# Token numbers of an expert's list from 12 products with four moving columns, added in pairs by VectorE

### Which function is being tuned?

```python
def _moe2_ref(x, w_gate, w1, w2):          # N, D, E, F = 1536, 512, 8, 1024
    cap = N // E                           # 192
    logits = x @ w_gate
    order = np.argsort(-logits.flatten())
    assigned = -np.ones(N, dtype=np.int64)
    counts = np.zeros(E, dtype=np.int64)
    for idx in order:
        tok, e = (int(idx) // E, int(idx) % E)
        if assigned[tok] >= 0 or counts[e] >= cap:
            continue
        assigned[tok] = e
        counts[e] += 1
        ...
    for e in range(E):
        mask = assigned == e
        h = np.maximum(x[mask] @ w1[e], 0.0)
        out[mask] = h @ w2[e]
```

### What was edited?

The 24 products of a list (12 tiles times two parts, two moving columns each) become 12 products with four moving columns: both parts lie side by side, and the accumulator has four columns. The two parts of a number are added by VectorE, which reduces pairs of columns where it only cast them before. Nothing else is changed.

```diff
--- before.py
+++ after.py
@@ -1339,7 +1339,9 @@
                 V.tensor_tensor(ids[:, :, :, 0], tokid[:], ids[:, :, :, 1], ALU.subtract).then_inc(s_list, 1)
                 yield
                 dve.wait_ge(s_ids, k + 1)
-                V.tensor_copy(tid[:, 2 * k:2 * k + 2], PS[0:HALF, 3, 32:34]).then_inc(s_tid, 1)
+                with nc.allow_low_precision("whole numbers under 2048 are exact"):
+                    V.tensor_reduce(tid[:, 2 * k:2 * k + 2], PS[0:HALF, 3, 32:36].rearrange("p (u a) -> p a u", u=2),
+                                    AX.X, ALU.add).then_inc(s_tid, 1)
                 yield
 
             for ph in range(PHASES):
@@ -1690,9 +1692,8 @@
                 pe.wait_ge(s_list, k * KL + LIST_AT["ida"])
                 pe.wait_ge(s_oh2, (k + 1) * (NT + 4))
                 for t in range(NT):
-                    for u in range(2):
-                        ins = T.matmul(PS[0:HALF, 3, 32:34], place_oh[:, t, :], ids[:, t, u], start=t == 0 and u == 0,
-                                       stop=t == NT - 1 and u == 1)
+                    ins = T.matmul(PS[0:HALF, 3, 32:36], place_oh[:, t, :], ids[:, t].rearrange("p u a -> p (u a)"),
+                                   start=t == 0, stop=t == NT - 1)
                 ins.then_inc(s_ids, 1)
 
             def x_transposed(k, b):
```

### What did one profiled run look like?

How to read it: one execution, slowest core, us unless ns; L and a number is a source line. 1 busy time by engine, 2 the same in 40 slices (tenths; PEclk the granted TensorE clock), 3 DMA queues, 4 the chain that set the end, 5 groups by cost and what they waited for, 6 DMA issues and landing times.

```text
span 1435.9 us, 25226 instructions
## 1 busy us (share of the span) xinstructions
PE 1367.4 (95%) x9242; PEld 1236.9 (86%) x9242; DVE 1012.7 (71%) x2258; ACT 642.4 (45%) x1180; POOL 95.8 (7%) x112
## 2 busy tenths in 40 slices
PE   8996899999999999999999999999999956999997
PEld 5885889989998898998999899899899846888997
DVE  5566987787778888778777887877877557786000
ACT  5773445345445434544543553454455212343422
POOL 4550100000000000000000000000000000101111
PEclk9998899999999999999999999999999976999999
DMA  8751133313322332332233233133223005564430
GB/s 188 184 160 41 56 112 117 117 63 112 117 91 85 118 102 74 117 117 71 104 117 129 76 118 115 61 117 117 83 93 117 0 30 190 207 246 162 168 123 22
DMA packets 109489, 159.23 MB, mean 111 GB/s; under 512 B 37744, under 2 KB 43888, under 8 KB 109424
## 3 DMA queue, kind: packets, MB, share of 16 engines
q1 hardware_dynamic: 107376, 152.09, 32.1%
q0 software_dynamic: 2048, 6.29, 1.4%
HBM read 152.08 MB, written 6.29 MB: 110 GB/s over the span
## 4 chain that ended last, share of the span: by engine, by line
PE 85%; DVE 8%; ACT 2%; issue 2%; POOL 1%; DMA 1%; SPq 0%; another core or an unknown queue 0%; DVEq 0%; POOLq 0%; ACTq 0%
PE PS L1591 22%; PE PS L1592 22%; PE PS L1593 22%; PE PS L1747 5%; PE PS L1730 5%; PE PS L1556 2%; DVE G L1379 1%; PE PS L1527 1%; DVE w1lo L943 1%; PE PS L1777 1%; PE PS L1537 1%; PE PS L1694 1%; DVE w2lo L1078 1%; DVE xlo L949 1%; ACT sc L657 1%
## 5 line engine op out<-in xcount | busy, mean ns | idle before, releaser
L1591 PE MATMUL PS<-xhi,w1hi 128*128 128x256 f32 x1344 | 383.4, 285 | 11.4 <-DVE h_sum L1087 9.1
L1592 PE MATMUL PS<-xlo,w1hi 128*128 128x256 f32 x1344 | 382.8, 285 | 1.1 <-issue 1.1
L1593 PE MATMUL PS<-xhi,w1lo 128*128 128x256 f32 x1344 | 382.7, 285 | 0.0
L1591 PE MATMUL PS<-w2hi,hhi 128*128 128x512 f32 x768 | 299.5, 390 | 0.5 <-DVE w2lo L1078 0.5
L1592 PE MATMUL PS<-w2lo,hhi 128*128 128x512 f32 x768 | 299.3, 390 | 0.0
L1593 PE MATMUL PS<-w2hi,hlo 128*128 128x512 f32 x768 | 298.8, 389 | 0.0
L697 ACT COPY h_sum<-PS 128x512 f32<-128x512 f32 x144 | 84.6, 588 | 441.7 <-PE PS L1593 441.7
L1591 PEld LDWEIGHTS PS<-xhi,w1hi 128*128 128x128 f32 x1344 | 260.5, 194 | 14.2 <-issue 6.3
L1592 PEld LDWEIGHTS PS<-xlo,w1hi 128*128 128x128 f32 x1344 | 260.6, 194 | 1.8
L1593 PEld LDWEIGHTS PS<-xhi,w1lo 128*128 128x128 f32 x1344 | 260.4, 194 | 1.2 <-issue 1.2
L1105 DVE SCALAR_TENSOR_TENSOR acc<-PS,prob_e,acc 128x512 f32<-128x512 f32 x180 | 134.6, 748 | 78.2 <-PE PS L1593 78.2
(11 more groups left out here) (229 smaller groups left out, 1608.2 us busy)
## 6 DMA issues: line engine op xcount, KB each, us to landing
raw<-in_w SPq DMA_DIRECT2D x96, 1024.0 KB, 6.6
expert_weights<-in_w SPq DMA_DIRECT2D x10, 2048.0 KB, 13.7
raw<-in_w SPq DMA_DIRECT2D x6, 2048.0 KB, 7.9
vs<-in_v SPq DMA_DIRECT2D x16, 192.0 KB, 3.2
x_rows<-acc SPq DMA_DIRECT2D x3, 1024.0 KB, 8.2
vw<-in_v SPq DMA_DIRECT2D x16, 120.0 KB, 3.1
qs<-in_qT SPq DMA_DIRECT2D x4, 384.0 KB, 4.0
kp<-in_kT SPq DMA_DIRECT2D x4, 384.0 KB, 4.8
```

Source lines behind the costliest of these rows:

```text
L1591: T.matmul(o, whi, xh, start=first, stop=False, skip_group_check=shared)
L1592: T.matmul(o, whi, xl, start=False, stop=False, skip_group_check=shared)
L1593: return T.matmul(o, wlo, xh, start=False, stop=last, skip_group_check=shared)
```

### How fast was the old version?

| | |
|---|---|
| time, median of 3 | 1431.8 us (1431.74 to 1432.79) |
| time of the profiled execution | 1437.66 us |
| its span | 1435.9 us |
| TensorE products busy | 1367.4 us (95%), 9242 products |
| TensorE weight loads busy | 1236.9 us (86%) |
| VectorE busy | 1012.7 us (71%) |
| ScalarE busy | 642.4 us (45%) |
| GpSimd busy | 95.8 us (7%) |
| chain that ended last | TensorE 85%, VectorE 8%, ScalarE 2% |

### Faster or slower?

Change in run time: -0.36%.

The changed kernel took 1426.47 us (median of 6, 1426.16 to 1427.94) beside 1431.77 us of the kernel before (median of 6): ratio 0.9964, 95% interval 0.9952 to 0.9976. It is 5.3 us faster; 1427.3 us had been forecast.

The account below looks back on a forecast made before the run. The chain of waits was taken to run through all eight groups of token-number products on TensorE, 10.0 us in all. Forecast: 1431.8 - 5.0 + 0.5 = 1427.3 us, between 1426.0 and 1429.6 us; faster 0.83.

Parts of the forecast that it names:

- The main cause: Token-number products on TensorE: time goes by their number, so half of each of eight groups goes, 5.0 us in all.
- the halves would reach the end: Routing tail: products can begin 0.5 us earlier at the second list; the last two lists' halves count in full.
- The other side that had been feared: Gather and VectorE/ScalarE waits swallow lists one to six; only the last two pay, 1.0 us: 1430.8 us; within 0.2%: 0.14.
- The 43 ns: Time per two-column token-number product (24 take 1.04 us); 12 neighbouring eight-column products take 45 ns each.
- The reduction: VectorE's reduction of four columns costs no more than that of eight, 0.17 us; only the first gather waits for it.
- Half a microsecond of loss: 0.5 us taken off the gain for the first list's gather, which may meet weight transfers, and for small waits.

### Why was the prediction right?

The forecast was 1427.3 us, and 1426.47 us were measured, 5.3 us below the kernel before.

- The main cause is the one that was named: the time of a list's token-number products goes by their number and not by the two or four columns that each moves, so 12 products in place of 24 halve each of the eight groups. On the chain of waits the groups fell from 9.93 us to 5.19 us, by 4.74 us; 5.0 us had been forecast for them. With the 24 products put back, and the four columns and the reduction kept, the kernel took 1432.26 us, and the gain was gone. With TensorE's program made as long as before by 96 small products at the start it took 1426.46 us, and the gain stayed.
- That the halves would reach the end was right, if narrowly at the second list: VectorE's idle time there fell from 0.61 to 0.06 us. TensorE lies on the path at all eight lists: 36 more products in each list added 14.2 us of groups to the chain, every stretch from list to list grew by at least 1.6 us, and the kernel took 20.3 us more (some 5 us of that because the clock fell three times). The other side that had been feared, with the gain of the middle lists lost in waits for VectorE and ScalarE, did not come.
- The 43 ns was read from neighbouring products, which was enough here because all of them load 96-column tiles. Told as a price of a product it would have been wrong: 36 more products in each list took 44 ns each with tiles of 96 columns (1446.76 us in all) and 24 ns with tiles of 128 (1436.62 us). What a product costs goes with its stationary tile.
- The reduction was put at no more than 0.17 us. It took 0.147 us, as the cast had (0.146).
- Half a microsecond of loss was put in for the first list's gather and for small waits. In the profiled executions the gather gave back 0.18 us to the weight transfers that were still running (332 GB/s in its first microsecond against 59 before), and the clock took 0.3 us: it rose to its upper level at nearly the same moment (1208.25 before, 1208.25 to 1208.50 after), though the expert products that follow the gather began 0.46 us earlier. That the two make the half microsecond is luck, for the clock was no term of the sum, and its part differs between executions: with the 24 products put back these expert products began at 1204.81, 0.35 us earlier than in the kernel before, and the clock rose only between 1209.75 and 1210.00. The Trainium skill, TensorE: Matmul & The Clock Gate, section "What's actually happening", calls the window of the clock's monitor free-running; a rise that does not follow the work agrees with it, and three executions do not prove it.
- By these terms, 4.74 less some 0.5 us, the gain would be 4.2 us, and 5.3 us were measured. The 1.1 us between lies inside the measurement's interval (0.9952 to 0.9976, 3.4 to 6.9 us), and where it comes from was not settled. One candidate is the first list: the stretch from its group to the second list's took 29.69 us in the kernel before and 30.56 us with the 24 products put back, with groups of the same length, so what this list pays differs by 0.9 us from one execution to another.
- The clock sometimes falls behind the groups, which the prediction did not have. It fell twice in the profiled execution with 24 products put back, three times with 48 on tiles of 96 columns, once with 36 of the 48 on tiles of 128, and never between the second list and the last expert products in the two profiled executions with 12. But it did not fall there in the profiled execution of the kernel before either; that one had long waits instead in three phases, the same three behind which the clock fell with 48 products. Of 19 timed executions of the kernel before five took 1435.3 to 1436.3 us, about two drops above the rest (1431.0 to 1432.9). Their mean granted clock was 0.972 to 0.973, that of the rest 0.975 to 0.977; the profiled execution with two drops had 0.973. So drops are the likely reason of these five, though no trace of one was taken. Of eleven with 12 products in a list none was over 1428 us. The 5.3 us do not rest on this: the six timed executions of the kernel before behind it took 1430.9 to 1432.8 us, and none was among the long ones. How often the change avoids a drop is open.

### What carries over to other kernels?

Where a product moves only a few columns, count the products, each of which loads its stationary tile, and not the columns: here 24 with two columns took 1.04 us and 12 with four 0.50 us. So operands that share a stationary tile belong side by side in one product, and the sum over them can be left to an engine that reads the result anyhow, if its reduction costs what its copy did. Look at which engine holds the chain behind each group before the halves are counted as gain. And take a difference from the timed executions: here the two profiles alone would have told 9.7 us where 5.3 were won, and 5.8 of the 9.7 us stood in three long waits of one execution.

### What did the runs show of the hardware that was not expected?

- Products with a stationary tile of 128 bf16 columns follow each other almost twice as fast as those with a tile of 96: with 36 more products of four moving columns in each list, these took 0.88 us with the one and 1.58 us with the other, and 1.10 us against 3.01 us at the lower clock. One-hot tiles padded to 128 columns were not tried.
- A product pays for its tile again even when the product ahead of it had the same one: 24 products took 1.04 us with the two of a tile next to each other and with the two 12 apart.
- TensorE's clock fell from its upper to its lower level behind groups of small products, though TensorE had not stood idle for long: with 24 products put back it was busy for 3.59 of the 4 us from 1243 to 1247, which hold the third list's group, and the clock fell at 1247.4. Each drop cost 1.4 to 1.7 us of the 16 expert products behind it. Why it falls in one execution and not in the next is not shown.
